# Attention on one core with q and k turned together, the shift in one row, one read per weighed head, and most sums inverted in the dense stage

### What does this kernel compute?

```python
# q, k, v: (4, 12, 448, 64) f32;  N = 1792 tokens, 768 wide
q_n, k_n = rmsnorm(q, g_q), rmsnorm(k, g_k)
scores = 64 ** -0.5 * q_n @ k_n.T
attn = exp(scores - scores.max(-1))
attn = attn / (attn.sum(-1) + 1e-9)
x = (attn @ v) laid out as (1792, 768)
x = relu(x @ w_in) ** 2 @ w_out                  # dense stage, 768 -> 2048 -> 768
e = argmax(x @ w_gate)                           # 8 experts, one per token
out = softmax(x @ w_gate)[e] * sigmoid(x @ w_output_gate)[e] * (relu(x @ w1[e]) @ w2[e])
```

### What was edited?

- q and k of a block of rows lie side by side in qk_n and are transposed together: one turn of four transposes per head where there were two, the order of PE's step moved to suit.
- The score operands are stacked anew: q_hh holds the high part of q twice, k_hl the high and low parts of k; k_oh holds ones and the high part of k, q_ml the negated maxima in its row 0 and the low part of q. ScalarE writes the halves in three instructions where there were two.
- The maxima are transposed by four one-column transposes into one row, and one ScalarE instruction sets the shift where there were four.
- A weighed head is read by one 128x448 copy into even_raw or odd_raw, which lie where xhi and xlo will be. The finishing of a pair (sums copied out, inverted in four parts, two multiplications, split) is done for the first 6 pairs in the attention loop, one pair per six heads, and for the other 18 in the first three batches of the dense stage, one pair per two chunks.

The diff, cut to its core; the removed lines are those of the functions shown above. Comments name the engine.

```diff
# buffers
...
-        qk_n = [asb(f"qk_n{r}", [QP, 2 * TB, 2, D]) for r in range(3)]
+        qk_n = [asb(f"qk_n{r}", [QP, TB, 2, D]) for r in range(3)]
+        spare = asb("spare", [P, 1024])
...
+        q_hh = [asb(f"q_hh{r}", [P, S], F32R) for r in range(3)]
+        k_hl = [asb(f"k_hl{r}", [P, S], F32R) for r in range(3)]
+        q_ml = [asb(f"q_ml{r}", [P, S], F32R) for r in range(3)]
+        k_oh = [asb(f"k_oh{r}", [P, S], F32R) for r in range(3)]
+        maxima = [asb(f"maxima{r}", [QP, TB]) for r in range(3)]
         prob = [asb(f"prob{r}", [QP, TB, S]) for r in range(3)]
...
+        even_raw = lsb("even_raw", [P, PAIRS, S])
+        odd_raw = lsb("odd_raw", [P, PAIRS, S])
...
# which pair is finished in which step of the attention loop
+        def finishing(u, m):
+            if not isinstance(u, int):
+                return u - 2, m
+            return (KD - 1, m - (HEADS - 6)) if HEADS - 6 <= m <= SPLIT else (None, None)
...
# GpSimd
...
             def normalize(u, m):
                 i, r = 6 * u + m, m % 3
                 pool.wait_ge(inv_rms, i + 1)
                 if behind(u, m, 3):
...
+                    pool.wait_ge(turned, i - 2)
+                wide = [QP, 2, TB, D]
+                pool.tensor_tensor(qk_n[r][:].rearrange("p t a d -> p a t d"), qk_raw[r][:],
+                                   rrms[m % 2][:].unsqueeze(3).broadcast_to(wide), ALU.mult).then_inc(normed, 1)
+            def scale_pair(n):
+                pool.wait_ge(sums_inverted, 4 * n + 4)
+                pool.tensor_tensor(x_full[0:D], pair_of(even_raw, n, slice(0, D)), sums[0:D], ALU.mult).then_inc(pair_scaled, 1)
+                pool.wait_ge(pair_scaled, 2 * n + 1)
+                pool.tensor_tensor(x_full[D:P], pair_of(odd_raw, n, slice(D, P)), sums[D:P], ALU.mult).then_inc(pair_scaled, 1)
+                pool.wait_ge(pair_scaled, 2 * n + 2)
+            def pair_low(n):
                 pool.wait_ge(x_high, n + 1)
...
+                pool.tensor_tensor(pair_of(xlo, n), x_full[:], pair_of(xhi, n).bitcast(F32), ALU.subtract).then_inc(x_low, 1)
             def step(u, m):
...
                 if there(u, m + 4):
                     normalize(u, m + 4)
                 if there(u, m + 5):
                     inverse_rms(u, m + 5)
...
+                n, phase = finishing(u, m)
+                if phase == 4:
+                    if there(u, m + 5):
+                        pool.wait_ge(inv_rms, 6 * u + m + 6)
+                    scale_pair(n)
+                if phase == 5:
+                    pair_low(n)
             over_heads(pool, step)
...
                     if post and c == STORE_AT:
                         wait_rows(b - 1)
                     low_w_out(C1 * b + c + 1, c + 1)
                     if post and c == STORE_AT:
                         store_rows()
...
+                    if more and c < 2 * KD and c % 2 == 1:
+                        pool.wait_ge(w_out_low, C1 * b + c + 2)
+                        scale_pair(KD * b + KD + c // 2)
+                        pair_low(KD * b + KD + c // 2)
...
# ScalarE
...
             def set_shift(u, m):
                 i, r = 6 * u + m, m % 3
                 act.wait_ge(max_turned, i + 1)
                 if isinstance(u, int) and m == 0:
                     act.wait_ge(const_set, 6)
...
+                act.activation(q_ml[r][0:1], turn[0:1], ACT.Copy, scale=-1.0).then_inc(shift_set, 1)
+            def high_q(u, m):
+                i, r = 6 * u + m, m % 3
+                act.wait_ge(turned, i + 1)
                 if isinstance(u, int) and m == 0:
                     act.wait_ge(gains_set, 2)
...
+                act.mul(q_hh[r][0:D], turn[0:D], gain[0:D, 0:1]).then_inc(q_high, 1)
+            def high_k(u, m):
+                r = m % 3
+                if isinstance(u, int) and m == 0:
+                    act.wait_ge(const_set, 6)
+                act.copy(k_oh[r][D:P], turn[D:P]).then_inc(k_high, 1)
+            def high_q_again(u, m):
+                i, r = 6 * u + m, m % 3
+                act.wait_ge(q_high, i + 1)
+                act.copy(q_hh[r][D:P], q_hh[r][0:D].bitcast(F32)).then_inc(q_copied, 1)
             def read_head(u, m):
-                i, r = 6 * u + m, m // 2 % 3
+                i = 6 * u + m
                 act.wait_ge(weighed, i + 1)
...
+                if isinstance(u, int) and m == HEADS - 3:
+                    act.wait_ge(filled, 16 * E)
+                raw = odd_raw if m % 2 else even_raw
+                act.copy(pair_of(raw, 3 * u + m // 2), weigh).then_inc(head_read, 1)
+            def set_sums(n, odd):
+                act.wait_ge(head_read, 2 * n + 2)
+                if not isinstance(n, int) or n > 0:
+                    act.wait_ge(pair_scaled, 2 * n)
+                if odd:
+                    act.activation(sums[D:P], pair_of(odd_raw, n, slice(0, D)), ACT.Copy, bias=EPS_SUM).then_inc(sums_set, 1)
+                else:
+                    act.activation(sums[0:D], pair_of(even_raw, n, slice(D, P)), ACT.Copy, bias=EPS_SUM).then_inc(sums_set, 1)
+            def pair_high(n):
                 act.wait_ge(pair_scaled, 2 * n + 2)
-                act.copy(xhi[:, ds(n, 1)].rearrange("p a s -> p (a s)"), x_pair[m % 3][:]).then_inc(x_high, 1)
+                act.copy(pair_of(xhi, n), x_full[:]).then_inc(x_high, 1)
             def step(u, m):
                 if filling(u, m):
                     square(u, m + 5)
                 if there(u, m - 2):
                     read_head(u, m - 2)
+                if there(u, m):
+                    exp_half(u, m, 0)
                 if there(u, m + 1):
                     set_shift(u, m + 1)
                 if there(u, m):
-                    exp_half(u, m, 0)
+                    exp_half(u, m, 1)
                 if there(u, m + 3):
...
+                    high_q(u, m + 3)
+                    high_k(u, m + 3)
+                    high_q_again(u, m + 3)
                 if there(u, m + 5) and not filling(u, m):
                     square(u, m + 5)
...
+                n, phase = finishing(u, m)
+                if phase == 0:
+                    set_sums(n, 1)
+                if phase == 5:
+                    pair_high(n)
+                    if not isinstance(n, int):
+                        set_sums(n + 1, 0)
+                if isinstance(u, int) and m == 11:
+                    set_sums(0, 0)
             over_heads(act, step)
...
+            def finish_pair(b, c):
+                n = KD * b + KD + c // 2
+                if c % 2 == 0:
+                    set_sums(n, 0)
+                    set_sums(n, 1)
+                else:
+                    pair_high(n)
             def dense_batch(b, post, more):
+                if more:
+                    finish_pair(b, 0)
                 for c in range(1, C1):
                     chunk(C1 * b, c, True)
+                    if more and c < 2 * KD:
+                        finish_pair(b, c)
...
# VectorE
...
-                dve.tensor_reduce(maxima[r][:, D + 2 * c:D + 2 * c + 2], banks[0:QP, 1:3, 0:S], AX_X, ALU.max).then_inc(row_max, 1)
+                dve.tensor_reduce(maxima[r][:, 2 * c:2 * c + 2], banks[0:QP, 1:3, 0:S], AX_X, ALU.max).then_inc(row_max, 1)
...
             def low_k(u, m):
                 i, r = 6 * u + m, m % 3
                 dve.wait_ge(k_high, i + 1)
-                dve.tensor_tensor(kT_hl[r][D:P], turn[D:P], kT_hl[r][D:P].bitcast(F32), ALU.subtract).then_inc(k_low, 1)
+                dve.tensor_tensor(k_hl[r][D:P], turn[D:P], k_oh[r][D:P].bitcast(F32), ALU.subtract).then_inc(k_low, 1)
             def copy_k(u, m):
...
+                r = m % 3
+                dve.tensor_copy(k_hl[r][0:D], k_oh[r][D:P].bitcast(F32)).then_inc(k_copied, 1)
+            def invert(n, part):
+                cols = slice(part * QP, part * QP + QP)
+                if part == 0:
+                    dve.wait_ge(sums_set, 2 * n + 2)
+                dve.reciprocal(sums[:, cols], sums[:, cols]).then_inc(sums_inverted, 1)
             def step(u, m):
                 if filling(u, m):
                     sums_of_squares(u, m + 5)
+                n, phase = finishing(u, m)
+                if n is not None and 1 <= phase <= TB:
+                    invert(n, phase - 1)
                 if there(u, m + 2):
                     max_half(u, m + 2, 0)
...
                 if there(u, m + 3):
                     low_q(u, m + 3)
+                    low_k(u, m + 3)
                 if there(u, m + 2):
                     max_half(u, m + 2, 1)
                 if there(u, m + 3):
-                    low_k(u, m + 3)
                     copy_k(u, m + 3)
                 if there(u, m + 5) and not filling(u, m):
...
+            def finish_pair(b, c):
+                for part in range(TB // 2):
+                    invert(KD * b + KD + c // 2, c % 2 * (TB // 2) + part)
             def dense_batch(b, post, more):
+                if more:
+                    finish_pair(b, 0)
```

(125 more changed lines are left out.)

47 lines of the change are left out of this document (2 added, 45 removed).

### What did one profiled run look like?

The page is one execution under the profiler, slowest core; times in us unless marked ns, Lnnn a source line. Parts: engine busy times, 40 slices in busy tenths (PEclk is TensorE's granted clock), DMA queues, the critical chain, the costliest instruction groups (busy, mean ns, idle before and its releaser), DMA issues.

```text
span 1240.6 us, 19614 instructions
## 1 busy us (share of the span) xinstructions
PE 1186.4 (96%) x6598; PEld 1039.1 (84%) x6598; DVE 629.1 (51%) x933; ACT 652.2 (53%) x1143; POOL 537.3 (43%) x382
## 2 busy tenths in 40 slices
PE   4999999999999999999999999994999999999997
PEld 3666666666599999999999999994999999999997
DVE  5789889889743334233433343324344444444443
ACT  3888888888843343333333333332445454444454
POOL 6477677677352222223222312231344444444443
PEclk9999999999999999999999999996999999999999
DMA  2154212211433332334233423343466556666655
GB/s 68 47 171 134 56 47 53 55 48 44 121 102 110 121 103 79 107 101 167 76 101 101 157 92 102 102 147 96 154 229 216 199 197 221 205 226 224 217 198 171
DMA packets 181884, 160.21 MB, mean 129 GB/s; under 512 B 31600, under 2 KB 156016, under 8 KB 181840
## 3 DMA queue, kind: packets, MB, share of 16 engines
q1 hardware_dynamic: 178960, 148.01, 37.3%
q0 software_dynamic: 2880, 11.63, 2.5%
HBM read 141.65 MB, written 19.72 MB: 130 GB/s over the span
## 4 chain that ended last, share of the span: by engine, by line
PE 90%; POOL 3%; issue 2%; ACT 1%; DVE 1%; DMA 1%; SPq 0%; POOLq 0%; ACTq 0%; DVEq 0%
PE banks L1068 12%; PE banks L1106 10%; PE banks L1108 10%; PE banks L1107 10%; PE banks L1170 6%; PE banks L1173 6%; PE banks L1166 6%; PE banks L1239 4%; PE banks L1241 4%; PE banks L1240 4%; PE banks L1053 3%; PE banks L1054 3%; PE banks L1029 3%; PE banks L1019 3%; POOL wout_lo L488 1%
## 5 line engine op out<-in xcount | busy, mean ns | idle before, releaser
L488 POOL TENSOR_TENSOR wout_lo<-w_raw,wout_hi 128x768 fp32r<-128x768 f32 x145 | 267.5, 1849 | 520.0 <-ACT wout_hi L628 519.3
L628 ACT CAST wout_hi<-w_raw 128x768 fp32r<-128x768 f32 x146 | 121.9, 835 | 150.2 <-PE banks L1241 75.8
L806 DVE TENSOR_TENSOR win_lo<-w_raw,win_hi 128x768 fp32r<-128x768 f32 x147 | 151.0, 1028 | 29.3 <-ACT win_hi L622 22.4
L1068 PE MATMUL banks<-prob,v_ones 112*128 112x448 f32 x384 | 161.2, 543 | 2.7 <-ACT out_pair L589 1.3
L813 DVE TENSOR_TENSOR g_raw<-g_raw 128x448 f32<-128x448 f32 x64 | 40.9, 639 | 235.7 <-ACT g_raw L639 235.5
L1166 PE MATMUL banks<-g_hi,wout_lo 128*128 128x448 f32 x384 | 143.9, 375 | 0.0
L1106 PE MATMUL banks<-xhi,win_lo 128*128 128x448 f32 (+1 forms) x384 | 141.1, 367 | 1.1 <-DVE logits L859 1.1
L1173 PE MATMUL banks<-g_hi,wout_hi 128*128 128x448 f32 x384 | 141.9, 369 | 0.0
L1170 PE MATMUL banks<-g_lo,wout_hi 128*128 128x448 f32 x384 | 141.9, 369 | 0.0
L1107 PE MATMUL banks<-xlo,win_hi 128*128 128x448 f32 (+1 forms) x384 | 140.4, 366 | 0.0
L1108 PE MATMUL banks<-xhi,win_hi 128*128 128x448 f32 (+1 forms) x384 | 140.4, 366 | 0.0
(11 more groups left out here) (145 smaller groups left out, 2352.0 us busy)
## 6 DMA issues: line engine op xcount, KB each, us to landing
w_raw<-in_moe_w_dram SPq DMA_DIRECT2D x168, 384.0 KB, 3.6
w_raw<-in_moe_w_in_dram SPq DMA_DIRECT2D x64, 384.0 KB, 3.9
w_raw<-in_moe_w_out_dram SPq DMA_DIRECT2D x64, 384.0 KB, 4.5
xrow<-sorted_rows SPq DMA_DIRECT2D x11, 772.0 KB, 6.6
sorted_rows<-empty_row SPq DMA_DIRECT2D x8, 772.0 KB, 4.2
qk_raw<-in_q_dram SPq DMA_DIRECT2D x48, 112.0 KB, 2.2
qk_raw<-in_k_dram SPq DMA_DIRECT2D x48, 112.0 KB, 2.2
v_ones<-in_v_dram SPq DMA_DIRECT2D x48, 112.0 KB, 2.5
```

The lines of the kernel that those rows point to most:

```text
L488: pool.tensor_tensor(wout_lo[c % 2][:], w_raw[c % RAW][:, 1], wout_hi[c % 2][:].bitcast(F32), ALU.subtract).then_inc(w_out_low, 1)
L806: dve.tensor_tensor(win_lo[c % 2][:], w_raw[c % RAW][:, 0], win_hi[c % 2][:].bitcast(F32), ALU.subtract).then_inc(w_in_low, 1)
L1068: mm = pe.matmul(weigh, v_ones[r][:, t], prob[m % 3][:, t], start=(t == 0), stop=(t == TB - 1))
```

### How fast was the old version?

| | |
|---|---|
| three runs, median (lowest to highest) | 1242.28 us (1241.93 to 1243.16) |
| the profiled execution, span | 1240.6 us |
| PE busy | 1186.4 us (96%) |
| DVE, ACT, POOL busy | 629.1, 652.2, 537.3 us (51%, 53%, 43%) |
| busy tenths in 40 slices, PE | 4999999999999999999999999994999999999997 |
| the same, DVE | 5789889889889743334233433343324344444443 |
| the same, ACT | 3888888888843343333333333332445454444454 |
| the same, POOL | 6477677677352222223222312231344444444443 |

### What did the forecast say?

The prediction took TensorE to pace attention. Savings of 9 us (turns), 7 us (longer steps) and about 4 us (fill), together 20 us, gave 1222 us, with 1213 to 1234 us holding it 8 times in 10.

### Faster or slower?

The kernel now needs 1.6% less time.

The changed kernel takes 1222.45 us (median, 1220.9 to 1222.86) against 1242.17 us before on the same chip: ratio 0.9842, 95% interval 0.9829 to 0.9854, so 19.7 us or 1.6% less. The forecast was 1222 us.

The account below looks back on a forecast made before the run.

Parts of the forecast that it names:

- TensorE paces attention: Attention loop: TensorE, busy 39.80 of 40 us, sets the step; one turn less, maxima dearer, net 0.19 us a head, 9 us.
- The longer steps come from ScalarE's split of a pair: Attention loop: steps of 6.72 instead of 6.43 us are those where ScalarE also splits a pair, so the weighing waits.
- Removing them is worth 0.15 us a head, 7 us: Attention loop: with fewer ScalarE instructions the longer step should fall to the shorter one, 0.15 us a head, 7 us.
- The fill is shorter by about 4 us: Filling of the attention pipeline: a shorter chain per head, with one turn and half as much to normalize, saves about 4 us.
- The 18 pairs finished in the dense stage: Dense stage: VectorE and ScalarE have room for the finishing moved there, so it costs at most 1 us.
- The feared chain behind the joint turn: Attention step: turn, highs, lows and copies end late, each head waits some 0.5 us, 24 us, total 1246; slower: chance 0.05.

### Why was the prediction right, and which terms were off?

The main cause of the 19.7 us is that TensorE's chain of instructions sets the time of attention, before the change and after it, and that the change shortened it. The two profiled spans differ by 21.7 us. Of these, 13.6 us were gained in 45 steps of the loop, where the mean step went from 6.51 to 6.21 us, and 6.0 us in the fill ahead of them. The 13.6 us of the loop are made up of three terms:

- 8.0 us from TensorE's own stream in the 43 steps that hold a turn, whose ordinary length went from 6.412 to 6.227 us: one turn of four transposes, 0.38 us in the chain of waits, fell away, and the turn of the maxima grew from 0.19 to 0.39 us;
- less 0.4 us in the last two steps, which hold no turn and have only the longer turn of the maxima;
- 6.0 us from the longer steps (every second one before, mostly 6.72 us, where ScalarE writes the high part of a pair ahead of reading the head that the weighing waits for): what the 43 steps took beyond their ordinary length fell from 6.7 to 0.7 us.

With the joint turn done twice in the changed kernel, the time rose by 15.9 us to 1238.32 us and every full step to 6.61 us. With three quarters of the turn of k left out of the kernel before, every step of its loop fell by 0.29 us (the whole time rose to 1300.84 us, as the wrong k gave the expert stage more matmuls). A turn added or taken is thus worth its full length in this loop, on either side of the change.

Point by point:

- *TensorE paces attention, and a turn is worth 0.38 us, less 0.19 us for the maxima, 9 us in all.* Right; 0.185 us a step, with 0.39 us for the new turn of the maxima. In the 45 steps that is 7.6 us net; the turns of the first five heads fall into the fill. In the chain four transposes with one column loaded take as long as four with 128. "TensorE: Matmul & The Clock Gate" of the Trainium skill, section Back-to-back issue gap, gives moving columns / 2.4 + 2.5 ns for isolated matmuls, which is 49 ns for 112 columns, an estimate, and says that this is too little for a stream with weight loads, where it has 81 ns at 128 columns. The trace shows 0.095 us per f32 transpose at a granted clock of 1.00, so here the measurement decides.
- *The longer steps come from ScalarE's split of a pair ahead of the reads that the weighing waits for.* Right: with the same instruction moved behind the next step's reads, and nothing else changed, the kernel before took 1236.0 us, 6.0 us less (interval 3 to 7 us). Its 45 steps took 5.2 us less, and 14 of its 19 long steps became 6.40 to 6.42.
- *Removing them is worth 0.15 us a head, 7 us.* A little too large: it was 6.0 us. 19 of the 45 steps were long, since the first long step is the eighth, and with smaller delays at the ends of the loop's body they held 6.7 us. Of these 0.7 us are left, one step in six that is 0.14 us long, where ScalarE splits a pair and copies sums ahead of the shift. The step that was mis-sized was spreading the mean of two steady steps over all 48 heads and expecting nothing to be left.
- *The fill is shorter by about 4 us.* Too small: the third head's scores start at 34.18 us and not at 40.21, 6.0 us sooner. Of the two reasons given, one turn in the chain and half as much to normalize, the second is worth about 1 us: TensorE's wait for the first normalized head went from 8.8 to 8.0 us, and with 1.04 us of GpSimd work added ahead of each of the first five turns the scores came 1.02 us later, once and not five times. The rest is argued and not shown by a run of its own. In the trace, TensorE's waits of over 0.15 us up to the third head's scores add up to 18.2 us before and 15.2 after. Three of them, 4.6 us, stood ahead of the turn of k, for VectorE's low part of q; they are gone (first line, before), and the one wait for the low and copied parts of k grew from 1.3 us (second line, after):

```profile
PE banks L1019 <- DVE qs L763: 4.6, 3, 3.1
PE banks L1052 <- DVE k_hl L795: 3.8, 1, 3.8
```

- *The 18 pairs finished in the dense stage cost at most 1 us.* No cost shows, and no gain. The stretch from the first dense matmul to the end was 1.25 us shorter in the profiled execution, but it scatters by 2 us between traces of kernels that are alike there. VectorE was 36 us busier in 200 us there, and PE waited for a result of it once, 0.3 us.
- *The feared chain behind the joint turn (turn, high, low, copies) would be late for the next rough product.* It was not: the steps of 6.23 us hold no wait.

That the total fell on the forecast to half a microsecond is partly luck: the loop brought 13.6 us and not 16, and the fill 6.0 and not 4. The other 2.1 us between the two profiled spans, from stretches for which nothing was counted, or a cost, are about as much as the spans differ by beyond the 19.7 us of the medians.

What the moves off ScalarE and VectorE gave apart from the shorter turns is mainly the end of the longer steps. With the single read of a head split into two again the changed kernel took 1225.53 us, 3.1 us more, and only the step that also splits a pair grew, to 7.05 us. The finishing of the 18 pairs was not put back into attention by itself, and neither was the shift in four instructions, so their shares are open. But over a quarter of the whole gain, 5.2 us in the loop, was to be had in the kernel before by moving one call.

### What carries over to other kernels?

Where the chain of waits runs through one engine back to back, count what the change adds to and takes from that engine's stream at its distances in the chain, and check the waits of each kind of step by itself: a step that comes only from some head on, or once in six, is counted as often as it occurs. Before moving work to another engine to remove a wait, try its place in the program order: behind what the bottleneck waits for, but not ahead of the moment when its own input is ready. That moment has to be read from the trace of the other engine; the split of a pair cost 90 us here where it stood ahead of that moment, and 6 us where it stood just ahead of the reads.

### What did the runs show of the hardware that was not expected?

VectorE's cast from SBUF to SBUF (64x448 into fp32r) takes 0.38 to 0.39 us alone, and took longer when it began while GpSimd was in the middle of its normalizing. With the split put on GpSimd, the cast began at 172.78 us and ended at 173.81, 0.24 us after the normalizing that GpSimd ran from 171.67 to 173.57. So it was in every second step from 79 us on, 0.24 or 0.25 us each time. In the changed kernel the same happens once in six steps, off the critical path:

```profile
171.82 1.04 POOL L452 TENSOR_TENSOR qk_n<-qk_raw,rrms 112x512 f32<-112x512 f32 x1
...
172.22 0.90 DVE L795 CAST k_hl<-k_oh 64x448 fp32r<-64x448 f32 x1
```

It ended 0.26 us after GpSimd's. By "SBUF — State Buffer" of the Trainium skill, section Who interferes with whom, a cast of VectorE can take the port pair that it shares with GpSimd, and the one that comes second blocks fully; the trace agrees, with 0.90 and 1.03 us for 0.38, all ending just behind GpSimd's instruction. The cost reached PE only where the next row maxima had no slack. The subtraction that reads PSUM beside SBUF (k_hl, 0.63 us) kept its time in all 32 steps between 100 and 300 us, 10 of which overlap an instruction of GpSimd.

Four transposes of a 112x1 column into one row cost PE 0.39 us, as much as four of 112x128, and two instructions with 68 columns loaded cost 0.19 us before. With the same 112 moving columns the number of columns loaded, 1, 68 or 128, made no difference.
